# Windowed attention in tiles of 64 queries with two heads on the partitions, ahead of two dense layers

### What is the reference?

```python
scores = (q @ k.transpose(0, 1, 3, 2)) / sqrt(D)        # B, H, S, D = 4, 8, 576, 64, f32
rel = pos[:, None] - pos[None, :]
mask_plain = (rel >= 0) & (rel < 32)                    # heads 0 to 3
mask_dil = (rel >= 0) & (rel < 128) & (rel % 4 == 0)    # heads 4 to 7
attn = softmax(where(mask, scores, -1e9)); x = attn @ v # x: 2304 tokens by 512
xn = x / sqrt(mean(x * x) + 1e-6) * rms_g
x = (silu(xn @ w_gate) * (xn @ w_val)) @ w_out          # 512 -> 1536 -> 512
P = exp(x @ w_gate2 - max); 8 Sinkhorn rounds over rows and columns
out = sum over 8 experts e of P[:, e] * (relu(x @ w1[e]) @ w2[e])   # 512 -> 1024 -> 512
```

### What does the change do?

A step is now a pair of heads over the whole sequence: nine tiles of 64 queries by 96 keys, with one head on partitions 0 to 63 and the other on 64 to 127. There are 16 steps in place of 64 units. Scores of a step lie in two neighbouring PSUM banks, two steps deep. The exponential no longer sums; a VectorE reduction over 864 elements makes the nine row sums. Multiplying, transposing, copying and weighing go in thirds of a step. The last steps' weighing, writing and squares stand inside the first chains of the gated layer, and buffers are placed so that they may.

```diff
-QT = 96
+QT = 64
 KW = QT + WINDOW
...
+            def scores(t, half):
...
+                nc.tensor.matmul(at[:, first * KW:last * KW], spread_b[:], mask[:, c // (PAIRS // 2), first * KW:last * KW],
                                  start=True, stop=False)
+                for i in range(first, last):
+                    for j in range(2):
+                        done = nc.tensor.matmul(at[head_rows(j), i * KW:(i + 1) * KW],
+                                                q_pad[:, c, j, i * QT:(i + 1) * QT],
+                                                k_t[:, c, key_start(i):key_start(i) + KW],
+                                                start=False, stop=(i == last - 1))
...
+            for t in range(STEPS):
+                if t >= 3:
+                    turn(t - 3, 0)
+                    turn(t - 3, 1)
+                scores(t, 0)
+                if t >= 3:
+                    turn(t - 3, 2)
+                    weigh(t - 3, 0)
+                    weigh(t - 3, 1)
+                scores(t, 1)
+                if t >= 3:
+                    weigh(t - 3, 2)
+            mean_squares(0)
+            turn(STEPS - 3, 0)
+            turn(STEPS - 3, 1)
+            spread(0)
+            spread(1)
+            turn(STEPS - 3, 2)
+            for part in range(THIRDS):
+                weigh(STEPS - 3, part)
+            for part in range(THIRDS):
+                turn(STEPS - 2, part)
...
             for k in range(UNITS1):
                 gate1(k)
                 if k == 0:
-                    mean_squares(1)
...
+                    for part in range(THIRDS):
+                        weigh(STEPS - 2, part)
+                    for part in range(THIRDS):
+                        turn(STEPS - 1, part)
+                    for part in range(THIRDS):
+                        weigh(STEPS - 1, part)
...
+                for i in range(first, last):
+                    done = nc.scalar.activation(expo[:, ring_at(t), i * KW:(i + 1) * KW], at[:, i * KW:(i + 1) * KW], ACT.Exp,
+                                                scale=DH ** -0.5, bias=neg_max[:, ring_at(t), i:i + 1])
...
+            def sum_rows(t):
+
+                d = denom[:, ring_at(t), :]
+                dve.wait_ge(exp_ready, t + 1)
+                nc.vector.tensor_reduce(d, expo[:, ring_at(t), :].rearrange("p (t n) -> p t n", n=KW), AX.X, ALU.add
+                                        ).then_inc(summed, 1)
+                dve.wait_ge(summed, t + 1)
                 nc.vector.tensor_scalar(d, d, 1e-9, None, ALU.add).then_inc(denom_ready, 1)
...
+            for t in range(STEPS + 1):
+                if t >= 1:
+                    maxima(t - 1)
+                if t >= 4:
+                    write_x(t - 4)
+                if t >= 2:
+                    sum_rows(t - 2)
+                if t >= 5:
+                    add_squares_of(t - 5)
...
+            leave_x2(0, X_FIRST[1:2])
+            sum_rows(STEPS - 1)
+            leave_x2(0, X_FIRST[2:4])
+            write_x(STEPS - 3)
+            leave_x2(0, X_FIRST[4:])
             for k in range(UNITS1):
...
                 if k == 0:
-                    invert_rms(1)
+                    write_x(STEPS - 2)
+                    write_x(STEPS - 1)
+                    for t in range(STEPS - 3, STEPS):
+                        add_squares_of(t)
```

More of the change, by code:

```diff
@@ L18 @@
 WINDOW, DILATION = 32, 4
-SCORE_BANKS = (0, 1, 6, 7)
-SPREAD_BANKS = (1, 6, 1, 1, 1, 1)
+SPREAD_BANKS = (1, 0, 1, 1, 1, 1)
 PAIRS = H // 2
-QT = 96
+QT = 64
 KW = QT + WINDOW
 TILES = S // QT
-HALF = TILES // 2
 CLASS = S // DILATION
[L27 to L34, removed]
+STEPS = B * PAIRS
+THIRDS, THIRD = 3, TILES // 3
+FIRST_BANK = 5
+SCORE_AT = 512 - FIRST_BANK * KW
+TURNED_BANKS = (4, 5)
+WEIGHED_BANK, WEIGHED_AT = 6, 512 - FIRST_BANK * QT
+RING, TURNED = 3, 4
+GATE_SUMS, VAL_SUMS = (4, 5), (6, 7)
+GATE_UPPER, GATE_LOWER = {5: (0,), 6: (1, 2)}, {7: (0, 1), 8: (2,)}
+VAL_UPPER, VAL_LOWER = {7: (0,), 8: (1, 2)}, {9: (0, 1), 10: (2,)}
+OUT_UPPER, OUT_LOWER = 10, 11
 MASKED = -1.0e9 * DH ** 0.5
@@ L75 @@
 YS = 2 * DC
-SPLIT_GATE, SPLIT_VAL, SPLIT_OUT = (1, 6), (2, 1), (2, 6)
 BLOCKS = ((0, 6, 0), (6, 18, 6))
@@ L114, in at @@
             return nc.alloc_sbuf_tensor_at(name, shape, dt, offset=arena + offset)
-        q_pad = at("q_pad", 43008, [P, PAIRS, 2, S])
         k_t = at("k_t", 0, [P, PAIRS, S])
[L118 to L121, removed]
+        q_pad = at("q_pad", 24576, [P, PAIRS, 2, S])
+        v_t = at("v_t", 43008, [P, PAIRS, 2, TILES, DH])
+        first_sum = at("first_sum", 61440, [P, 2, HALF_D, TS])
+        expo_t = at("expo_t", 67584, [P, TURNED, THIRD * P])
+        mask = at("mask", 167680, [P, 2, TILES * KW], BF16)
+        expo = at("expo", 98304, [P, RING, TILES * KW])
         square = at("square", 116736, [P, S])
         mean_w = at("mean_w", 114688, [P, P])
[L124 to L128, removed]
+        row_max = at("row_max", 108672, [P, RING, TILES])
+        neg_max = at("neg_max", 108800, [P, RING, TILES])
+        denom = at("denom", 108928, [P, RING, TILES])
+        inv_den = at("inv_den", 109056, [P, RING, TILES])
+        spread_b = at("spread_b", 109184, [P, P], BF16)
         route_raw = at("route_raw", 115776, [P, DC, E])
@@ L134, in build @@
         gated = at("gated", 98304, [P, 2, FC, TS])
-        first_sum = at("first_sum", 98304, [P, 2, HALF_D, TS])
         act_hi = at("act_hi", 104448, [P, 2, FC, TS], F32R)
@@ L173, in build @@
         pv_ready = sem("pv_ready")
+        summed = sem("summed")
         denom_ready = sem("denom_ready")
@@ L235, in build, with ring_at, scores_of, weighed @@
         stored = sem("stored")
[L237 to L243, removed]
+        def ring_at(t):
+            return (t + 2) % RING
+        def scores_of(t):
+            return ps[:, :, :].rearrange("p k n -> p (k n)")[:, t % 2 * 1024 + SCORE_AT:t % 2 * 1024 + SCORE_AT + TILES * KW]
+        def weighed(rows, i, n=1):
+            start = WEIGHED_BANK * 512 + WEIGHED_AT + i * QT
+            return ps[rows, :, :].rearrange("p k n -> p (k n)")[:, start:start + n * QT]
         def head_rows(j):
@@ L317, in load_pair @@
                                  ).then_inc(qk_loaded[c], 16)
-                sp.dma_start(v_t[:, c, :, :, :].rearrange("p j t d -> p (j t d)"),
+                sp.dma_start(v_t[0:KW, c, :, :, :].rearrange("p j t d -> p (j t d)"),
                              v_win[bass.ds(b, 1), c, :, :].rearrange("a p n -> (a p) n")).then_inc(v_loaded[c], 16)
@@ L387, in _ @@
                 for c in range(PAIRS):
-                    sp.wait_ge(pv_ready, UNITS_B * b + (4 * (c + 1) - UNITS_B))
+                    sp.wait_ge(pv_ready, THIRDS * (PAIRS * (b - 1) + c + 1))
                     load_pair(b, c)
@@ L434, in stepped @@
                     pool.wait_ge(pool_step, steps)
-            stepped(nc.gpsimd.memset(ident_b[:], 0.0), wait=False)
+            stepped(nc.gpsimd.memset(spread_b[:], 0.0), wait=False)
             for kind in range(2):
                 stepped(nc.gpsimd.memset(mask[:, kind, :], 0.0))
-                first, rest = mask[:, kind, 0:KW], mask[:, kind, KW:].rearrange("p (t n) -> p t n", n=KW)
+                half = mask[0:QT, kind, :]
+                first, rest = half[:, 0:KW], half[:, KW:].rearrange("p (t n) -> p t n", n=KW)
                 for sign in (1, -1):
@@ L448, in _ @@
                 if kind == 0:
-                    nc.gpsimd.affine_select(out=ident_b[:], in_=ident_b[:], compare_op=ALU.not_equal, fill=1.0,
+                    cols = spread_b[0:QT, 0:QT]
+                    stepped(nc.gpsimd.affine_select(out=cols, in_=cols, compare_op=ALU.not_equal, fill=1.0,
+                                                    base=0, pattern=[[-1, QT]], channel_multiplier=1), wait=False)
+                    cols = spread_b[0:QT, QT:P]
+                    nc.gpsimd.affine_select(out=cols, in_=cols, compare_op=ALU.not_equal, fill=1.0,
                                             base=0, pattern=[[-1, QT]], channel_multiplier=1
@@ L458, in _ @@
                     keys = edge - key_start(i)
-                    cols = mask[:, 1, i * KW:i * KW + keys]
+                    cols = mask[0:QT, 1, i * KW:i * KW + keys]
                     stepped(nc.gpsimd.affine_select(out=cols, in_=cols, compare_op=ALU.is_ge, fill=MASKED,
@@ L466, in _, with normalise @@
                                     pattern=[[-1, P]], channel_multiplier=1).then_inc(masks_ready, 1)
[L468 to L473, removed]
+            def normalise(t):
+                pool.wait_ge(inv_ready, t + 1)
+                for part in range(THIRDS):
+                    first = part * THIRD
+                    e3 = expo[:, ring_at(t), first * KW:(first + THIRD) * KW].rearrange("p (t n) -> p t n", t=THIRD)
+                    inv = inv_den[:, ring_at(t), first:first + THIRD].unsqueeze(2).to_broadcast([P, THIRD, KW])
```

(291 more changed lines are left out.)

### What does the profiler show before the change?

The page is one execution under the profiler, slowest core; times in us unless marked ns, Lnnn a source line. Parts: engine busy times, 40 slices in busy tenths (PEclk is TensorE's granted clock), DMA queues, the critical chain, the costliest instruction groups (busy, mean ns, idle before and its releaser), DMA issues.

```text
span 2088.5 us, 31042 instructions
## 1 busy us (share of the span) xinstructions
PE 2046.7 (98%) x11094; PEld 1886.0 (90%) x11094; DVE 1376.7 (66%) x2275; ACT 830.6 (40%) x1813; POOL 637.3 (31%) x611
## 2 busy tenths in 40 slices
PE   8889999999999999999999999999998999999999
PEld 7879999999989899899999998998997899899997
DVE  7767878777748755545545555555556777777776
ACT  7855554545433223233233233332333334334332
POOL 6754534544321121121122112112123333333331
PEclk9989999999999999999999999999999999999999
DMA  7411212122101011011001101101103121121121
GB/s 202 132 43 59 64 62 71 61 69 73 51 21 41 21 41 40 22 38 40 31 29 40 40 20 40 40 20 40 41 21 121 60 81 60 60 80 60 65 76 61
DMA packets 86089, 116.86 MB, mean 56 GB/s; under 512 B 5120, under 2 KB 56832, under 8 KB 86016
## 3 DMA queue, kind: packets, MB, share of 16 engines
q1 hardware_dynamic: 86016, 115.90, 17.1%
HBM read 111.17 MB, written 4.72 MB: 55 GB/s over the span
## 4 chain that ended last, share of the span: by engine, by line
PE 91%; DVE 4%; ACT 2%; issue 2%; POOL 0%; DMA 0%; SPq 0%; DVEq 0%; POOLq 0%; ACTq 0%
PE ps L771 15%; PE ps L773 15%; PE ps L772 15%; PE ps L761 15%; PE ps L762 15%; PE ps L760 15%; ACT expo L960 1%; PE ps L670 1%; DVE x L1392 1%; DVE act_lo L1430 1%; PE ps L703 1%; DVE denom L1289 0%; DVE row_max L1276 0%; PE ps L666 0%; DVE acc L1532 0%
## 5 line engine op out<-in xcount | busy, mean ns | idle before, releaser
L771 PE MATMUL ps<-x,w_hi 128*128 128x384 f32 x1848 | 625.9, 339 | 17.0 <-DVE x L1392 9.1
L773 PE MATMUL ps<-x,w_lo 128*128 128x384 f32 x1848 | 623.0, 337 | 0.0
L772 PE MATMUL ps<-x,w_hi 128*128 128x384 f32 x1848 | 622.1, 337 | 0.0
L1532 DVE SCALAR_TENSOR_TENSOR acc<-ps,prob,acc 128x512 f32<-128x512 f32 x528 | 382.6, 747 | 167.0 <-PE ps L762 167.0
L760 PE MATMUL ps<-w_hi,h_hi 128*128 128x512 f32 x1152 | 450.2, 391 | 4.2 <-DVE acc L1532 4.2
L762 PE MATMUL ps<-w_hi,h_lo 128*128 128x512 f32 x1152 | 451.1, 392 | 0.0
L761 PE MATMUL ps<-w_lo,h_hi 128*128 128x512 f32 x1152 | 450.9, 391 | 0.0
L771 PEld LDWEIGHTS ps<-x,w_hi 128*128 128x128 f32 x1848 | 349.5, 189 | 30.0 <-DVE x L1392 10.9
L1052 ACT ACTIVATE ps<-ps 128x384 f32<-128x384 f32 x132 | 62.7, 475 | 761.8 <-PE ps L773 761.8
L1403 DVE TENSOR_TENSOR y_c<-ps,y_c 128x384 f32<-128x384 f32 x132 | 73.5, 557 | 439.8 <-PE ps L773 439.8
L772 PEld LDWEIGHTS ps<-x,w_hi 128*128 128x128 f32 x1848 | 349.6, 189 | 2.3
(11 more groups left out here) (142 smaller groups left out, 2518.3 us busy)
## 6 DMA issues: line engine op xcount, KB each, us to landing
w_raw<-w SPq DMA_DIRECT2D x128, 512.0 KB, 4.1
w_raw<-w_gate SPq DMA_DIRECT2D x18, 512.0 KB, 4.8
val_raw<-w_val SPq DMA_DIRECT2D x18, 512.0 KB, 3.6
w_raw<-w_out SPq DMA_DIRECT2D x18, 512.0 KB, 3.7
v_t<-v_win SPq DMA_DIRECT2D x16, 384.0 KB, 4.6
k_t<-kT SPq DMA_DIRECT2D x16, 288.0 KB, 3.1
q_pad<-qT SPq DMA_DIRECT2D x32, 144.0 KB, 4.1
result<-acc SPq DMA_DIRECT2D x5, 768.0 KB, 3.6
```

The costliest lines, as they stand in the source:

```text
L771: nc.tensor.matmul(dst, hi, x_hi, start=(opens and c == 0), stop=False, skip_group_check=True)
L772: nc.tensor.matmul(dst, hi, x_lo, start=False, stop=False, skip_group_check=True)
L773: last = nc.tensor.matmul(dst, lo, x_hi, start=False, stop=(c == HALF_D - 1), skip_group_check=True)
L1532: nc.vector.scalar_tensor_tensor(out=o, in0=y, scalar=weight, in1=o, op0=ALU.mult, op1=ALU.add).then_inc(o_free, 1)
```

### What were the times without the change?

| | before |
|---|---|
| three runs, median (lowest to highest) | 2090.27 us (2088.3 to 2090.66) |
| profiled execution, its time and its span | 2090.57 us, 2088.5 us |
| busy: TensorE, VectorE, ScalarE, GpSimd | 98%, 66%, 40%, 31% |
| mean granted clock of TensorE | 0.991 |
| share of the chain that ended last: TensorE | 91% |

### What did the forecast say?

The prediction took TensorE, VectorE and ScalarE, all nearly full, to bound the attention stage. 24 us off the stage less 6 us given back in the first dense chain made -18 us: 2072 us, range 2058 to 2087.

### Did it help?

Run time went up by 2.8%.

The changed kernel takes 2145.73 us (median of four runs, 2143.85 to 2149.38) against 2089.28 us: 1.0278 times as long, 95% interval 1.0266 to 1.029. The profiled execution has a span of 2141.9 us, 53.4 us more than before.

The account below looks back on a forecast made before the run.

Parts of the forecast that it names:

- dependency gaps: Attention stage: allowance that brings a step from about 4.5 us of engine work to the expected 5.3 us.
- 24 us earlier: Attention stage: 16 steps, each 1.5 us shorter, were to take 24 us off the stage.
- The pace of a step: Attention stage: one step, a pair of heads, was to take 5.3 us, against about 6.8 us before.
- VectorE's maxima and row sums: Each attention step on VectorE: about 1.05 us for maxima over 864 and 0.95 us for the new row sums.
- Two heads side by side: Scores on TensorE: 36 passes replace 24, but two heads run together, as in weighing, with 12 passes in 0.65 us.
- The work moved into the dense layer: First dense chain: the last two or three heads' weighing, writes and squares move there and give back 6 us.
- The rival, slower by the clock: Attention stage: TensorE waits more and loses its clock, a step needs over 7.5 us, about 2105 us; slower had chance 0.12.
- VectorE's price per instruction: VectorE in attention: pays per instruction as well as per element, 408 ns for an addition to three numbers.
- the three small operations of a step: Each attention step on VectorE: three small operations were put at 0.8 us of its 4.3 us.

### Why was the prediction wrong?

The forecast was 18 us faster; the kernel became 56 us slower. The main cause is a late fetch: k and q of the next batch are released by the weighing (the product of the softmax with v), three steps behind the scores, and needed one step later. TensorE therefore waits 12 times for a transfer, 52.3 us in all, and begins the work after each wait at the slow clock. With k and q fetched as soon as their scores are made, all else as changed, the time falls by 60.5 us, from 2145.73 to 2085.22 us.

- **Where the step failed.** The prediction took 5.3 us for a step, one pair of heads, from what the engines do and "dependency gaps", and never asked when the inputs of a step arrive: the wait for the transfer was put at nothing. A step took 11.3 us on average, and the stage ended 43.6 us later (158.97 us against 115.41) where the prediction had it end 24 us earlier. Counting lags would have shown it: a buffer reused every four steps, released three steps late, leaves less than one step, and the transfer needs 5.3 us from issue of k to landing of q (80.67 to 85.97 us). The rows of before could not warn, since there the wait was hidden; the release condition in the code could.
- **The pace of a step.** Without the late fetch this was nearly right. Ten steps took 5.46 us each, where 5.3 was forecast, and an undisturbed one 4.86, where the same work before took 5.82 at its best. VectorE's maxima and row sums take 1.06 and 1.04 us (1.05 and 0.95 forecast). The stage ended 18.5 us earlier in place of 24, for the most part because of a 6.3 us wait at the first fetch of the second batch.
- **Two heads side by side.** This was right too: at full clock 20 score passes over 96 columns take 0.98 us, 49 ns each, where six over 128 columns took 0.66 us, 110 ns each; by their columns alone 96 would take 82 ns, an estimate from the 110. The Trainium skill, TensorEngine Tiling (Array Packing), section Tiling Modes, says that separate tiles of the array can work in parallel; the trace agrees with these numbers.
- **The work moved into the dense layer.** The prediction gave 6 us back here, since VectorE's splits hold TensorE. The loss is there, but 6 us were too few, and the reason covers a part of it. From the first mean squares to the spread of the scale over the third tile of tokens the changed kernel took 66.0 us (158.97 to 224.98) where the kernel before took 51.7 (115.41 to 167.09), 14 us more. About 7 of them are an order on GpSimd: the last squares, which wait for the last writes, stood ahead of the sums of the next gate weights; ScalarE's split waits for those, and behind it stands the copy that TensorE needs. On top of the early fetch, with these sums moved ahead of the last two squares, the stretch took 58.5 us in place of 65.8. A wait of TensorE for VectorE's split, as forecast, is 4.0 us in the changed kernel and still 4.7 us with the sums moved; the rest was not taken apart.
- **The rival, slower by the clock.** The prediction gave 2105 us for a TensorE that waits more and loses its clock. It did, and the granted clock fell to 0.74 from 40 to 80 us; with matmuls put into the waits it was 1.00 there, and the kernel took 17.1 us less. But the rival priced the clock and not the wait, and did not say for what TensorE would wait; by difference, about 43 of the 60.5 us are the wait. Idle time by itself did not bring the clock down there: with the early fetch TensorE is idle 5.6 us of these 40, and the clock is 1.00. The Trainium skill, TensorE: Matmul & The Clock Gate, section HAM oscillation — how this bites in real kernels, describes a kernel whose every tile starts at the low clock since it waited for a transfer; the trace agrees (1.80 us against 0.98 for the same block).
- **VectorE's price per instruction.** The prediction read 408 ns, the mean of an addition to three numbers per partition in the kernel before, as such a price. It is not: the same addition to nine numbers takes 172 ns in the changed kernel, and the rest is time beside GpSimd (see the last section). The sum hardly suffers: 0.8 us were put for the three small operations of a step, which take 0.56 us (0.17, 0.17 and 0.22).

About the same delay put into the kernel before, its tiles unchanged, made it 76 us slower (2164.73 against 2088.49 us): the loss belongs to the release of the fetch, not to the tiles.

### What carries over to other kernels?

When a change lengthens steps or deepens a pipeline, count again, for each buffer filled by a transfer, the steps from its release to its next use, and hold that against the transfer's time from issue to landing; here the margin fell from about a step and a half to none, with hardly a change in the line that releases it. Release each buffer by its own last reader: q and k by the scores, v by the weighing. The Trainium skill, DMA: Bandwidth & Descriptors, section Rules for kernel authors, gives the general form, to issue early and wait late; the 60.5 us that the earlier issue gave back agree.

### What did the runs show of the hardware?

A VectorE instruction on nine numbers per partition can take as long as a GpSimd instruction that runs beside it. Two rows of the timeline of the kernel with the early fetch (start us, us, engine, line, operation, tiles):

```profile
65.71 1.14 POOL L506 TENSOR_TENSOR square<-acc 128x576 f32<-128x576 f32 x1
65.81 1.07 DVE L1310 TENSOR_SCALAR neg_max<-row_max 128x9 f32<-128x9 f32 x1
```

In the changed kernel, where GpSimd did nothing beside it, this multiplication took 0.17 us all 16 times. Here it began after GpSimd's square and ended with it, at 66.88 against 66.85 us, and ScalarE's exponentials waited for it; in this kernel it took 0.17 to 1.07 us.

The 408 ns for an addition to three numbers in the kernel before are, by its trace, the same thing. Of its 64 additions 31 took more than 0.3 us, and each of these ended within 0.03 us of the end of a GpSimd instruction that ran beside it; in the changed kernel no addition ran beside one, and all took 0.17 us. One case in the kernel before:

```profile
91.34 1.14 POOL L485 TENSOR_TENSOR square<-acc 128x576 f32<-128x576 f32 x1
...
91.41 0.55 DVE L1276 TENSOR_REDUCE row_max<-ps 96x3 f32<-96x384 f32 x1 [1.03 <-PE ps L670]
...
91.89 0.62 DVE L1289 TENSOR_SCALAR denom<-denom 96x3 f32<-96x3 f32 x1
```

The maximum over PSUM in the middle row ran in its usual time within the same GpSimd instruction (0.55 us against a mean of 0.54), so it is not VectorE as a whole that waits. No run changed GpSimd's work alone to test this.
